# First product of a dense expert layer by fifteen block products instead of seven and four

**Profiler page.** How to read it: one execution, slowest core, us unless ns; L and a number is a source line. 1 busy time by engine, 2 the same in 40 slices (tenths; PEclk the granted TensorE clock), 3 DMA queues, 4 the chain that set the end, 5 groups by cost and what they waited for, 6 DMA issues and landing times.

```text
span 1237.0 us, 22774 instructions
## 1 busy us (share of the span) xinstructions
PE 1187.4 (96%) x8837; PEld 1144.3 (93%) x8838; DVE 658.4 (53%) x1139; ACT 506.0 (41%) x958; POOL 138.4 (11%) x133
## 2 busy tenths in 40 slices
PE   7999579999999869999999999999999999999999
PEld 7888569998899769999999999999999999999998
DVE  8999644443344455536355665545455646363633
ACT  5677425454454443323243443333333434232421
POOL 5467212222222100000000000000000000000000
PEclk9999879999999979999999999999999999999999
DMA  7886412443344241110203140303030121111001
GB/s 248 280 265 225 160 37 96 146 164 109 114 169 150 85 147 59 52 52 10 94 1 103 52 154 1 102 1 103 1 97 7 56 99 52 52 51 52 2 1 51
DMA packets 57125, 114.38 MB, mean 92 GB/s; under 512 B 7424, under 2 KB 37120, under 8 KB 57040
## 3 DMA queue, kind: packets, MB, share of 16 engines
q1 hardware_dynamic: 50064, 97.65, 23.7%
q0 software_dynamic: 3520, 10.82, 2.6%
q10 hardware_dynamic: 3456, 4.72, 1.0%
HBM read 98.43 MB, written 14.75 MB: 91 GB/s over the span
## 4 chain that ended last, share of the span: by engine, by line
PE 88%; DVE 2%; ACT 2%; issue 1%; DMA 1%; ACTq 0%; POOL 0%; POOLq 0%; DVEq 0%
PE bank L848 21%; PE bank L850 21%; PE bank L849 21%; PE bank L770 3%; PE bank L772 3%; PE bank L771 3%; PE bank L782 3%; PE bank L784 3%; PE bank L783 3%; PE bank L793 2%; PE bank L672 1%; PE bank L757 1%; PE bank L844 1%; PE bank L687 0%; PE bank L681 0%
## 5 line engine op out<-in xcount | busy, mean ns | idle before, releaser
L1183 ACT ACTIVATE act_hi<-bank 128x512 fp32r<-128x512 f32 x192 | 114.8, 599 | 387.3 <-PE bank L850 381.5
L848 PE MATMUL bank<-w_hi,act_hi 128*128 128x384 f32 x768 | 261.0, 340 | 0.0
L850 PE MATMUL bank<-w_hi,act_lo 128*128 128x384 f32 x768 | 259.0, 337 | 0.0
L849 PE MATMUL bank<-w_lo,act_hi 128*128 128x384 f32 x768 | 258.6, 337 | 0.0
L1740 DVE SCALAR_TENSOR_TENSOR act_lo<-bank,act_hi 128x512 fp32r<-128x512 f32 x192 | 132.4, 690 | 159.8 <-ACT act_hi L1183 156.2
L1749 DVE TENSOR_TENSOR bank<-bank,seven 128x512 f32<-128x512 f32 x96 | 67.2, 700 | 199.7 <-PE bank L850 196.6
L848 PE MATMUL bank<-xs_hi,w_hi 128*128 128x256 f32 x576 | 162.8, 283 | 7.1 <-DVE act_lo L1740 4.2
L849 PE MATMUL bank<-xs_lo,w_hi 128*128 128x256 f32 x576 | 161.7, 281 | 0.0
L850 PE MATMUL bank<-xs_hi,w_lo 128*128 128x256 f32 x576 | 161.3, 280 | 0.0
L849 PEld LDWEIGHTS bank<-w_lo,act_hi 128*128 128x128 f32 x768 | 145.2, 189 | 0.0
L848 PEld LDWEIGHTS bank<-w_hi,act_hi 128*128 128x128 f32 x768 | 144.6, 188 | 0.0
(11 more groups left out here) (228 smaller groups left out, 2126.8 us busy)
## 6 DMA issues: line engine op xcount, KB each, us to landing
w_raw<-w1b SPq DMA_DIRECT2D x12, 1536.0 KB, 6.5
w_raw<-w2b SPq DMA_DIRECT2D x12, 1536.0 KB
inputs<-qka SPq DMA_DIRECT2D x24, 512.0 KB, 4.7
w_raw<-w1a SPq DMA_DIRECT2D x7, 1536.0 KB, 7.2
w_raw<-w2a SPq DMA_DIRECT2D x7, 1536.0 KB
inputs<-gated SPq DMA_DIRECT2D x24, 256.5 KB, 3.1
vin<-v SPq DMA_DIRECT2D x24, 256.0 KB, 4.7
x_rows<-x_sb ACTq DMA_DIRECT2D x24, 192.0 KB, 2.7
```

What stands on the lines that cost most here:

```text
L848: pe.matmul(o, hi, x_hi, start=first, stop=False, skip_group_check=True)
L849: pe.matmul(o, hi, x_lo, start=False, stop=False, skip_group_check=True)
L850: return pe.matmul(o, lo, x_hi, start=False, stop=True, skip_group_check=True)
L1183: act.activation(act_part(act_hi, j, r, t), both(o), ACT.Relu).then_inc(act_high, 1)
```

**Old kernel.**

| | before |
|---|---|
| time, median of 3 runs | 1239.15 us (1237.34 to 1241.37) |
| the profiled execution, first to last instruction (its span) | 1237.0 us |
| PE, DVE, ACT, POOL busy | 1187.4 (96%), 658.4 (53%), 506.0 (41%), 138.4 (11%) us |
| chain that ended last | PE 88%; the matmuls of lines 848, 849 and 850 21% each |
| dense stage, 128x512 rectify on ACT (line 1183) and low half on DVE (line 1740) | 599 and 690 ns |
| dense stage, 128x384 weighted add into the output on DVE (line 1728) | 608 ns |
| dense stage, 128x256 high half on ACT (line 1169) | 402 to 403 ns |
| waits of PE from 440 us to the end, by the view of waits | DVE act_lo 4.2 us, once; DVE xs_lo 2.9 us, once |

**Computes.**

```python
def _moe2_ref(x, domain_probs, w1, w2):          # x 3072x384, w1 4x384x1024, w2 4x1024x384
    p = domain_probs / (domain_probs.sum(-1, keepdims=True) + 1e-09)
    out = np.zeros((N, D), dtype=np.float32)
    for e in range(E):
        h = np.maximum(x @ w1[e], 0.0)
        out += p[:, e:e + 1] * (h @ w2[e])
    return out.astype(np.float32)
```

**Change tried.** The dense stage walks through two groups of 1,536 tokens, four experts, two halves of the hidden width and two blocks of 768 tokens: 32 units. In a unit the first product is cut into 2 hidden by 3 model by 3 token blocks and made by fifteen products of sums (`ORDER`), each of 2 x 3 matmuls 256 columns wide; between them stand six pieces of the second product for the unit before, each of 12 matmuls 384 columns wide. The 12 sums of a weight half and all its low halves are made on GpSimd (`a_part`, `a_rest`), and so are the low halves of the second weights and of eight of the fifteen token operands. The token sums of a block are 16 operations of 128x256 on VectorE in two parts (`x_sums`), its 15 high halves are made on ScalarE (`x_highs`), and the last seven low halves on VectorE (`x_rest`). VectorE combines banks with eight operations of 128x512 in each unit, and ScalarE copies five banks aside. The first weight half is prepared on GpSimd during the sparse stage, between its gathers and scatters; the activations are kept for thirds of a block.

```diff
...
-OPS, SUMS, PIECES = 7, 4, 5
+SUBS = GT // BLOCKS
+THIRD = 2 * P
+BLK = 3 * THIRD
+UNITS = GROUPS * E2 * 2 * BLOCKS
+SETS = UNITS // BLOCKS
+QUAD = FT // 2
+ORDER = (5, 1, 11, 7, 2, 8, 12, 6, 14, 10, 15, 9, 13, 4, 3)
+OPS = len(ORDER)
+SUMMED = (5, 1, 7, 2, 8, 12, 10, 15, 13, 4, 3)
+A_SUMS, X_SUMS = 12, 16
+KEPT, COMBINED, OUTPUTS = 5, 8, 6
+THIRDS = (1, 0, 2)
+SLOTS_ACT = 4
+POOL_OPS = 8
...
+            def a_rest(q, at):
+                pool.wait_ge(a_high, OPS * q + at + 1)
+                pool.tensor_tensor(a_op(a_lo, at), a_full(ORDER[at]), a_op(a_hi, at).bitcast(F32),
+                                   ALU.subtract).then_inc(a_low, 1)
...
+            for u in range(UNITS):
+                q, _, _, _, b = unit_of(u)
+                if b == 0:
+                    second_rest(q)
+                    if q + 1 < SETS:
+                        pool.wait_ge(quad_w1_loaded, 16 * (q + 2))
+                        pool.wait_ge(a_low, OPS * (q + 1))
+                        for part in range(6):
+                            a_part(q + 1, part)
+                elif q + 1 < SETS:
+                    for at in range(9):
+                        a_rest(q + 1, at)
+                    if u == UNITS // 2 - 1:
+                        for i in ORDER[0:POOL_OPS]:
+                            x_rest(2, i)
+                    for at in range(9, OPS):
+                        a_rest(q + 1, at)
+                if u == 0:
+                    for i in ORDER[0:POOL_OPS]:
+                        x_rest(1, i)
+                if u == UNITS // 2:
+                    for i in ORDER[0:POOL_OPS]:
+                        x_rest(3, i)
...
+            def product(u, o, i, first=False):
+                q, g, e, j, b = unit_of(u)
+                at = ORDER.index(i)
+                if b == 0:
+                    pe.wait_ge(a_low, OPS * q + at + 1)
+                if e == 0 and j == 0:
+                    x = g * BLOCKS + b
+                    if at < POOL_OPS:
+                        pe.wait_ge(x_low_first, POOL_OPS * x + at + 1)
+                    else:
+                        pe.wait_ge(x_low_last, (OPS - POOL_OPS) * x + at - POOL_OPS + 1)
                 for h in range(2):
+                    w = slice(h * P, (h + 1) * P)
+                    last = three(o[:, h * THIRD:(h + 1) * THIRD], a_hi[:, at, w], a_lo[:, at, w],
+                                 x_hi[b][:, at, :], x_lo[b][:, at, :], first and h == 0)
+                last.then_inc(product_done, 1)
+            def second(v, i):
+                q, _, _, _, b = unit_of(v)
+                slot, half = (3 * v + i // 2) % SLOTS_ACT, i % 2
+                at = SUBS * v + i
+                if half == 0:
+                    pe.wait_ge(act_low, OUTPUTS * v + (3, 6, 6)[i // 2])
+                if i == 0 and b == 0:
+                    pe.wait_ge(quad_low, 2 * q + 2)
+                if at >= 2:
+                    pe.wait_ge(dy_used, at - 1)
+                t = slice(half * P, (half + 1) * P)
+                for f in range(QUAD):
+                    last = three(d_y[i % 2][:, 0:MODEL], act_hi[:, slot, f, t], act_lo[:, slot, f, t],
+                                 w2_at(quad_hi, q)[:, f, :], w2_at(quad_lo, q)[:, f, :], f == 0)
+                last.then_inc(dy_ready, 1)
...
+            def unit(u):
+                m, y, r, s, k, l = bank_roles(u)
+                if u >= 1:
+                    pe.wait_ge(combined, COMBINED * (u - 1) + 5)
                 else:
+                    pe.wait_ge(raw_copied, SUBS)
+                product(u, m, 5, True)
+                if u >= 1:
+                    pe.wait_ge(act_low, OUTPUTS * (u - 1) + 3)
+                product(u, y, 1, True)
+                product(u, r, 11, True)
+                product(u, s, 7, True)
+                between(u, 0)
+                pe.wait_ge(kept, KEPT * u + 2)
+                product(u, r, 2)
+                pe.wait_ge(combined, COMBINED * u + 1)
+                product(u, m, 8)
+                turned(u, 0)
+                between(u, 1)
+                pe.wait_ge(kept, KEPT * u + 3)
+                product(u, r, 12)
+                pe.wait_ge(combined, COMBINED * u + 2)
+                product(u, m, 6)
+                product(u, k, 14)
+                turned(u, 1)
+                between(u, 2)
+                pe.wait_ge(kept, KEPT * u + 5)
+                product(u, m, 10)
+                product(u, l, 15)
+                pe.wait_ge(combined, COMBINED * u + 4)
+                product(u, y, 9)
+                turned(u, 2)
+                between(u, 3)
+                pe.wait_ge(combined, COMBINED * u + 6)
+                product(u, r, 13)
+                pe.wait_ge(combined, COMBINED * u + 7)
+                product(u, m, 4)
+                turned(u, 3)
+                between(u, 4)
+                pe.wait_ge(combined, COMBINED * u + 8)
+                product(u, m, 3)
+                turned(u, 4)
+                between(u, 5)
+                turned(u, 5)
...
+            def x_highs(x):
+                act.wait_ge(raw_copied, SUBS * (x + 1))
+                if x >= 2:
+                    act.wait_ge(product_done, OPS * (UNITS // 2 - 3 + x))
+                for at in range(OPS):
+                    i = ORDER[at]
+                    if i not in B_RAW:
+                        act.wait_ge(x_summed, X_SUMS * x + HIGH_AFTER[i])
+                    act.copy(x_hi[x % BLOCKS][:, at, :], x_full(x, i)).then_inc(x_high, 1)
...
+            x_highs(0)
+            for u in range(UNITS):
+                unit(u)
+                if u == 0:
+                    x_highs(1)
+                if u == UNITS // 2:
...
+            def unit(u):
+                m, y, r, s, k, l = bank_roles(u)
+                done = OPS * u
+                part_of = COMBINED * u
+                def rest(o, r, third, source):
+                    slot = (3 * u + THIRDS.index(third)) % SLOTS_ACT
+                    dve.wait_ge(act_high, OUTPUTS * u + o)
+                    dve.scalar_tensor_tensor(out=act_part(act_lo, slot, r), in0=both(source), scalar=0.0,
+                                             in1=act_part(act_hi, slot, r).bitcast(F32), op0=ALU.max, op1=ALU.subtract
                                              ).then_inc(act_low, 1)
+                if u >= 2:
+                    accumulate(u - 2, 5)
+                dve.wait_ge(kept, KEPT * u + 1)
+                dve.wait_ge(product_done, done + 2)
+                dve.tensor_tensor(m[:, :], n_kept[:, :], y[:, :], ALU.subtract).then_inc(combined, 1)
+                if u == UNITS // 2 - 1:
+                    x_sums(2, 0)
+                if u >= 1:
+                    accumulate(u - 1, 0)
+                dve.wait_ge(kept, KEPT * u + 2)
+                dve.wait_ge(product_done, done + 6)
+                if u >= 1:
+                    dve.wait_ge(act_low, OUTPUTS * u - 2)
+                dve.tensor_tensor(k[:, :], m[:, :], r_first[:, :], ALU.subtract).then_inc(combined, 1)
+                dve.wait_ge(kept, KEPT * u + 3)
+                dve.tensor_tensor(r_second[:, :], r_second[:, :], s[:, :], ALU.subtract).then_inc(combined, 1)
+                if u == UNITS // 2 - 1:
+                    x_sums(2, 1)
+                if u >= 1:
+                    accumulate(u - 1, 1)
+                dve.wait_ge(kept, KEPT * u + 4)
+                dve.tensor_tensor(y[:, :], y[:, :], r_third[:, :], ALU.add).then_inc(combined, 1)
+                dve.wait_ge(combined, part_of + 4)
+                dve.tensor_tensor(r_third[:, :], s[:, :], r_third[:, :], ALU.subtract).then_inc(combined, 1)
+                rest(1, 1, 1, k)
+                if u >= 1:
+                    accumulate(u - 1, 2)
+                dve.wait_ge(product_done, done + 10)
+                dve.wait_ge(combined, part_of + 3)
+                dve.tensor_tensor(r[:, :], m[:, :], r_second[:, :], ALU.add).then_inc(combined, 1)
+                dve.wait_ge(combined, part_of + 6)
+                dve.tensor_tensor(m[:, :], m[:, :], n_kept[:, :], ALU.subtract).then_inc(combined, 1)
+                rest(2, 1, 0, l)
+                rest(3, 0, 1, y)
+                if u == 0:
+                    x_sums(1, 0)
+                    x_sums(1, 1)
+                if u == UNITS // 2 - 1:
+                    x_rest(2)
+                if u >= 1:
+                    accumulate(u - 1, 3)
+                dve.wait_ge(product_done, done + 14)
+                dve.wait_ge(combined, part_of + 5)
+                dve.tensor_tensor(r_third[:, :], r_third[:, :], m[:, :], ALU.subtract).then_inc(combined, 1)
+                rest(4, 1, 2, r)
+                rest(5, 0, 2, r_third)
+                if u >= 1:
+                    accumulate(u - 1, 4)
+                rest(6, 0, 0, m)
+                if u == UNITS // 2:
+                    x_sums(3, 0)
+                    x_sums(3, 1)
...
+            for u in range(UNITS):
+                unit(u)
+                if u == 0:
```

(308 more changed lines are left out.)

490 lines of the change are left out of this document (147 added, 343 removed).

**Forecast.** TensorE was taken to bound the dense stage: 1239 us, less 33 for removed matmuls, plus 18 given back at changes of block, gives 1224 us, 8 times in 10 between 1209 and 1240.

**After the run.** The kernel now needs 0.56% more time.

The kernel after takes 1247.15 us (median of 5 runs, 1242.97 to 1248.81), the kernel before 1239.5 us (5 runs): ratio 1.0056, 95% interval 1.0041 to 1.0071. It is 7.65 us slower, where 15 us less had been forecast.

What follows compares the result with a forecast made beforehand.

Steps and rivals of the forecast that it cites:

- The saving: Dense-stage stream on TensorE: 288 matmuls of 256 columns removed at 0.115 us each, 33 us, all on the path.
- the steady units hide VectorE's, ScalarE's and GpSimd's work: Steady units: each product finds its bank ready a microsecond or more early, a 2.1 us second-product piece standing in between.
- the 0.64 forecast: GpSimd in the units: about 0.64 us per 128x256 piece, from 1,281 ns for 128x512; some 21 us in two units.
- the sum of what the changes of block give back: Changes of block in units 0, 1, 15 and 17: some 18 us left after subtracting TensorE's earlier waits.
- its terms of 7, 4, 3 and 5 us: Give-back at changes of block: about 7 us in unit 0, 4 in unit 1, 3 in unit 15, 5 in unit 17.
- the 7.1 us that TensorE waited before: TensorE's waits in the kernel before, 7.1 us, subtracted from the give-back at changes of block.
- Its first term: Unit 0: sixteen VectorE sums of 0.42 us precede the combination the fifteenth product waits for, about 7 us.
- Unit 1 (forecast about 4 us): Unit 1: waits for high halves and combinations queued behind the sums, about 4 us.
- unit 15 (3 us): Unit 15: the second group costs about 3 us there.
- unit 17 (5 us): Unit 17: the second group costs about 5 us there.
- The way to a slower time that was named: All 32 units: GpSimd and VectorE slow each other, bank combinations come late, 1 us lost per unit; about 1256 us.

**Why the prediction was wrong.**

The change makes the kernel 7.65 us slower because preparing the token operands of blocks 1 to 3 holds TensorE up. With that preparation alone left out (the output is then another one) the kernel took 1213.3 us instead of 1247.15: 33.9 us less. That this is nearly the 33.3 us that the stream saves is chance. In all, 41 us are given back; the other 7 us or so remain without that preparation too, most of them at the start of the dense stage and in its first two units.

- The saving, forecast as 288 matmuls of 0.115 us or 33 us, was right. Steps of 16.19 us, 48 of them, became units of 23.24 us, 32 of them: 777.0 - 743.7 = 33.3 us.
- That the steady units hide VectorE's, ScalarE's and GpSimd's work behind the second product was right: between 493 and 814 us, and from 887 us to the end, TensorE waits for nothing. GpSimd's 128x256 operation took 0.74 us there and not the 0.64 forecast, which cost nothing.
- The step that failed is the sum of what the changes of block give back, forecast as some 18 us; it was 41. TensorE's waits in the dense stage are 42.8 us instead of 14.5 before, 28.3 more; slow matmuls, most of them at half clock behind such waits, cost 12.8 us instead of 5.1, 7.7 more; the first product starts 3.5 us later apart from its wait. The forecast named most of the places, but priced their waits too low and had no term for the other two. Nor does its sum come out as written: its terms of 7, 4, 3 and 5 us are 19, and less the 7.1 us that TensorE waited before they are 12, not 18.
- Its first term, about 7 us in unit 0 by sixteen token sums of 0.42 us on VectorE, was the most mis-sized. The wait was 13.9 us, since the sums took 12.8 us: with GpSimd's weight sums beside them they took 0.82 to 0.95 us each for the most part. With GpSimd's weight sums moved into its idle time, and VectorE's queue as it was, most of them took 0.42 us, the wait was 8.0 us and the kernel 1241.4 us. The price had been read from a kernel whose GpSimd did nothing in that stage.
- In unit 0 it also missed 3.0 us: ScalarE's copy of a bank stands behind the high halves of the first block, all needed at once. Unit 1 (forecast about 4 us) waited 2.2 us, unit 15 (3 us) 4.4 + 0.6 us, and unit 17 (5 us) 5.1 + 1.3 + 0.7 us.
- The way to a slower time that was named, GpSimd and VectorE slowing each other in every unit's combinations, had the right pair of engines in the wrong place. The combinations read a bank and stayed at 0.70 us; the token sums, from SBUF to SBUF, doubled.
- The place in VectorE's queue was not the whole cause: with the second block's sums moved behind unit 0 the wait of 13.9 us fell to 1.1, but one of 10.9 us came in unit 1, 4.0 us of it because GpSimd's weight sums stood in its queue ahead of the low half that TensorE needed, and the kernel took 1241.5 us. With both moves it took 1237.5 us, 0.2% under the kernel before and 24.2 us above the kernel without the preparation. How much of these 24.2 us GpSimd still causes, and how much is the bare length of sums, high halves and low halves one after another, no run separates.

The Trainium skill, "SBUF — State Buffer", section "Who interferes with whom", says that a VectorE instruction with two SBUF inputs contends with a GpSimd instruction that reads SBUF, and that one with at most one SBUF input, outside the modes that use both ports, does not. This case's trace agrees: sums from two SBUF inputs went from 0.42 to as much as 0.95 us, combinations with one input in SBUF and one in a bank stayed at 0.70 us.

**What to carry to other kernels.**

Where a larger block saves matmuls, price the change from one block to the next apart from the stream: what must be made anew, through how many engines one after another, behind what in each engine's queue, and what work TensorE has meanwhile. When work moves to GpSimd, look up which VectorE operations have all inputs in SBUF and run at the same time, and don't price them by their duration alone: here 128x256 sums, one behind the other, took twice as long. Operations that read a bank kept their duration here. A long wait at TensorE costs more than its length when the matmuls behind it run at the lower clock: here 28.3 us of further waits came with 7.7 us of slower matmuls.

**What the runs showed of the hardware.**

- Two engines on SBUF: in unit 0 VectorE's sums and GpSimd's sums each started about 0.87 us apart. With no GpSimd operation beside it a VectorE sum starts 0.40 us after the one before (eight from 824.03 to 827.20 us), a GpSimd one about 0.70 beside VectorE operations that read a bank (866.57, 867.27, 867.96 us). Strict turns at those distances would be 1.10 us (an estimate from these rows), so the two overlap in part.
- A one-input VectorE operation was slowed too: the 128x256 multiplication by a constant (L1865), SBUF to SBUF, took 0.29 us with GpSimd idle and 0.81 us beside it, in units 0 and 16.
- After 13.9 us of idling TensorE's granted clock was half (0.50, the level of 1.2 GHz): 256-column matmuls behind it started 0.21 us apart (481.18, 481.39 us) instead of 0.12.
